# The last turn of an expert loop written out, its half slot without work for a further slot

### What does this kernel compute?

```python
def _moe2_ref(x, w_gate, w_noise, noise, w1, w2):
    # x: 3072 x 384, w1: 8 x 384 x 1024, w2: 8 x 1024 x 384
    ...
    for e in range(E):
        for k in range(2):
            mask = top2[:, k] == e
            ...
            h = np.maximum(x[mask] @ w1[e], 0.0)
            out[mask] += top2_w[mask, k, None] * (h @ w2[e])
    return out.astype(np.float32)
```

### What does the change do?

The loop makes six turns; the seventh is written out behind it, with constants for the slot's numbers. In its half slot (slot 30) ScalarE and VectorE leave out the splits of w1 and w2 and of the rows for slot 31, VectorE also the copies of its places and gates, and TensorE its transposes. SyncE leaves out the loads for slot 31 (rows and both weights) and waits for the smaller counts. The full slots of the written-out turn keep the order of the loop's slots (`peeled` instead of `isinstance`). GpSimd's code is the same, and runs under the changed `blocks`.

```diff
@@ -317,9 +317,19 @@
 
             for j in range(first, PEEL):
                 body(j, j % 2, False, False, 32 * j, None)
-            with eng.Fori(0, HALF) as it:
+            with eng.Fori(0, HALF - 1) as it:
                 for n in range(4):
                     body(it * 4 + (PEEL + n), (PEEL + n) % 2, n == 3, n == 2, it * 112 + 32 * (PEEL + n), it)
+            for n in range(4):
+                body((HALF - 1) * 4 + (PEEL + n), (PEEL + n) % 2, n == 3, n == 2, (HALF - 1) * 112 + 32 * (PEEL + n), HALF - 1)
+
+        def peeled(j):
+
+            return isinstance(j, int) and j < PEEL
+
+        def last(j):
+
+            return isinstance(j, int) and j == BLOCKS - 1
 
         def rank_bank(t):
 
@@ -580,13 +590,10 @@
                 for n in range(4):
                     prefetch_x(it * 4 + (PEEL - 2 + n), (PEEL + n) % 2, n == 3)
                     prefetch_w(it * 4 + (PEEL - 2 + n))
-            prefetch_x(BLOCKS - 2, BLOCKS % 2, False)
-            prefetch_w(BLOCKS - 2)
-
             for par in range(2):
-                sp.wait_ge(s_xb[par], 16 * (BLOCKS // 2 + 1))
-            sp.wait_ge(s_w1s, 16 * (BLOCKS + 1))
-            sp.wait_ge(s_w2s, 16 * (BLOCKS + 1))
+                sp.wait_ge(s_xb[par], 16 * ((BLOCKS + 1 - par) // 2))
+            sp.wait_ge(s_w1s, 16 * BLOCKS)
+            sp.wait_ge(s_w2s, 16 * BLOCKS)
             sp.wait_ge(s_add, 16 * (2 * FULL + HALF))
 
         @block.gpsimd
@@ -1072,6 +1079,12 @@
                               padrow[:]).then_inc(s_pad, 16)
 
             def routed(j, par, half, next_half, added, group):
+                if last(j):
+                    half_h_rows(group, 0)
+                    half_h_rows(group, 1)
+                    half_h(j, 0)
+                    half_h(j, 1)
+                    return
                 if half:
                     split_w1(j + 1, 1 - par, 0)
                     half_h_rows(group, 0)
@@ -1081,7 +1094,7 @@
                     half_h(j, 1)
                     split_w1(j + 1, 1 - par, 2)
                     split_w1(j + 1, 1 - par, 3)
-                elif isinstance(j, int):
+                elif peeled(j):
                     for n in range(4):
                         full_h(j, n)
                     for n in range(4):
@@ -1664,6 +1677,12 @@
             scaled_rows(1, 1, False)
 
             def routed(j, par, half, next_half, added, group):
+                if last(j):
+                    half_h(j, 0)
+                    half_h(j, 1)
+                    dve.wait_ge(s_add, added)
+                    scaled_rows(j, par, half)
+                    return
                 if half:
                     split_w1(j + 1, 1 - par, 0)
                     split_w1(j + 1, 1 - par, 1)
@@ -2060,7 +2079,8 @@
                 if half:
                     half_h_rows(par)
                     half_h(group, 0)
-                    block_rows(j + 1, 1 - par, next_half)
+                    if not last(j):
+                        block_rows(j + 1, 1 - par, next_half)
                     half_h(group, 1)
                 else:
                     for f in range(FT2):
```

### Where does the old version spend its time?

The page is one execution under the profiler, slowest core; times in us unless marked ns, Lnnn a source line. Parts: engine busy times, 40 slices in busy tenths (PEclk is TensorE's granted clock), DMA queues, the critical chain, the costliest instruction groups (busy, mean ns, idle before and its releaser), DMA issues.

```text
span 1021.6 us, 25874 instructions
## 1 busy us (share of the span) xinstructions
PE 995.6 (97%) x10431; PEld 928.4 (91%) x10431; DVE 729.5 (71%) x1712; ACT 476.4 (47%) x709; POOL 214.3 (21%) x229
## 2 busy tenths in 40 slices
PE   8899999999999999999999999999999999999994
PEld 7888898898898888898899999999999999999994
DVE  7988795893884886534568867767777677776774
ACT  4542345235326235232454556546565555646553
POOL 0464310210220120131135122121121211212211
PEclk8899999999999999999999999999999999999998
DMA  9440320420420330225756534252353515635211
GB/s 325 110 110 2 93 55 23 136 55 5 132 77 3 78 94 2 63 85 192 235 211 144 161 57 156 47 149 69 47 173 61 154 35 167 179 86 123 47 32 23
DMA packets 71460, 102.05 MB, mean 100 GB/s; under 512 B 28624, under 2 KB 59856, under 8 KB 70992
## 3 DMA queue, kind: packets, MB, share of 16 engines
q1 hardware_dynamic: 59296, 78.51, 25.7%
q0 software_dynamic: 10992, 20.70, 10.7%
q10 hardware_dynamic: 1088, 1.65, 0.5%
HBM read 140.53 MB, written 29.51 MB: 166 GB/s over the span
## 4 chain that ended last, share of the span: by engine, by line
PE 91%; DVE 4%; ACT 3%; issue 1%; POOLq 0%; DVEq 0%; ACTq 0%; POOL 0%
PE ps L1876 43%; PE ps L2042 20%; PE ps L1925 8%; PE ps L1725 3%; PE ps L2053 2%; PE ps L1855 2%; PE ps L1831 2%; PE ps L1706 2%; PE ps L1843 2%; PE ps L1941 2%; PE ps L1765 1%; DVE prod L1163 1%; DVE x L1167 1%; ACT solve L855 1%; PE ps L1811 1%
## 5 line engine op out<-in xcount | busy, mean ns | idle before, releaser
L1876 PE MATMUL ps<-xr,wr_in 128*128 128x512 f32 x972 | 236.1, 396 | 0.4 <-DVE wr_in L1285 0.3
L1876 PEld LDWEIGHTS ps<-xr,wr_in 128*128 128x128 f32 x972 | 178.8, 188 | 39.8 <-DVE wr_in L1285 0.5
L1876 PE MATMUL ps<-xbT,w1r 128*128 128x256 f32 x1728 | 211.6, 284 | 0.7
L1876 PEld LDWEIGHTS ps<-xbT,w1r 128*128 128x128 f32 x1728 | 209.7, 192 | 2.6 <-issue 2.6
L2042 PE MATMUL ps<-w2r,hbT 128*128 128x384 f32 x1152 | 205.9, 336 | 0.0
L2042 PEld LDWEIGHTS ps<-w2r,hbT 128*128 128x128 f32 x1152 | 198.9, 188 | 0.0
L747 POOL DMA_INDIRECT out_rows<-yb,idx x55 | 90.6, 1647 | 377.6 <-DVE yb L1511 288.6
L958 ACT ACTIVATE hbT<-ps 128x512 fp32r<-128x512 f32 x96 | 57.3, 597 | 166.8 <-PE ps L1876 166.8
L1323 DVE TENSOR_TENSOR w1r<-w1s,w1r 128x768 fp32r<-128x768 f32 x128 | 121.1, 956 | 19.2 <-ACT w1r L942 17.1
L942 ACT CAST w1r<-w1s 128x768 fp32r<-128x768 f32 x128 | 104.4, 828 | 24.9 <-DMA w1s<-in_we 24.9
L1323 DVE TENSOR_TENSOR w2r<-w2s,w2r 128x768 fp32r<-128x768 f32 x128 | 113.7, 950 | 1.2 <-ACT w2r L946 1.2
(11 more groups left out here) (232 smaller groups left out, 1125.0 us busy)
## 6 DMA issues: line engine op xcount, KB each, us to landing
w1s<-in_we SPq DMA_DIRECT2D x32, 1536.0 KB
w2s<-in_we SPq DMA_DIRECT2D x32, 1536.0 KB
xb<-rows SPq DMA_DIRECT2D x25, 402.0 KB, 3.6
kv_s<-in_kv SPq DMA_DIRECT2D x24, 384.0 KB, 4.0
k_s<-in_k SPq DMA_DIRECT2D x12, 512.0 KB, 3.8
joint<-in_q SPq DMA_DIRECT2D x24, 256.0 KB, 4.8
out_rows<-padrow SPq DMA_DIRECT2D x13, 384.0 KB, 4.3
w_in<-in_w_blocks SPq DMA_DIRECT2D x3, 1152.0 KB, 11.7
```

The costliest lines, as they stand in the source:

```text
L1876: mm = pe.matmul(dst, w, m, start=(opens and n == 0), stop=(closes and n == len(todo) - 1))
```

### How long did it take before?

| | us |
|---|---|
| median of 3 runs | 1028.65 (1028.4 to 1030.18) |
| the profiled execution, its time | 1023.38 |
| its span | 1021.6 |
| TensorE matmul busy | 995.6 (97%) |
| TensorE weight load busy | 928.4 (91%) |
| VectorE busy | 729.5 (71%) |
| ScalarE busy | 476.4 (47%) |
| GpSimd busy | 214.3 (21%) |

### What did the forecast say?

The prediction took TensorE to bound the kernel through the expert loop, with VectorE late in the last half slot. Terms of 3.4 + 0.1 + 0.2 = 3.7 us took 1028.65 to 1024.9 us, range 1023.4 to 1026.8.

### What happened to the run time?

New time over old: 0.9961, so close to no change.

The changed kernel takes 1025.31 us (median of 6 runs, 1024.74 to 1025.56) against 1028.68 us (1028.4 to 1030.18) for the kernel before: 3.37 us less. The two medians stand as 0.9967; the ratio on record is 0.9961, with a 95% interval of 0.995 to 0.9972.

The account below looks back on a forecast made before the run.

Parts of the forecast that it names:

- TensorE bounds the loop, and constants in place of registers give it nothing: Expert loop, 945 to 980 us: TensorE busy 34.89 of 35.00 us, so constants instead of registers were expected to gain nothing.
- The scaling starts when TensorE is done, 3.4 us earlier: Last half slot: without VectorE's splits the scaling waits for TensorE alone, starting about 1008.2 instead of 1011.62, 3.4 us less.
- The scatter-adds of the slot before don't hold the scaling up: Before the last scaling: the previous slot's scatter-adds are done near 1006, before 1008.2, so they take nothing back.
- On TensorE three transposes go, worth 0.1 us: Last half slot: three transposes for the further slot go, mostly inside the wait for ScalarE, so counted as 0.1 us.
- GpSimd starts 0.2 us sooner with constants: Last scatter-add: GpSimd starts it 0.8 us after the scaling ends; constants for loop registers may shrink this some 0.2 us.
- The written-out code could starve TensorE of instructions and cost 6 us in a turn: Written-out last turn: TensorE waiting for instructions some 6 us over roughly 63, ending at 1031 us; slower had chance 0.05.
- The tail after the last scatter-add stays as it is: End of the kernel, after the last scatter-add: no change in time expected.

### Why was the prediction right, and which terms missed?

The prediction was 1024.9 us from 1028.65; measured were 1025.31 from 1028.68. The main cause is the one it named. In the last half slot, TensorE ended its last matmul 3.50 us before VectorE began the scaling of the output rows, because VectorE works in order and first had to finish its work for a slot that does not exist, its last part four differences of w2r of 3.55 us in all. After the change the scaling starts 0.14 us after the last matmul. The proof is a kernel that left nothing out, but did the scaling ahead of those four differences: it took 1024.92 us against 1028.27 us for the kernel before on the same chip. Its last turn was written out as well, and that alone gained nothing (1028.38 us). The Trainium skill (PSUM — Partial Sum Buffer, section Engine vs sequencer instructions) says that VectorE's queue is strictly first in, first out; the traces agree, since with that order alone changed the scaling began 3.37 us earlier (4.55 us after the start of the last matmuls instead of 7.92).

Point by point:

- **TensorE bounds the loop, and constants in place of registers give it nothing.** Right within 0.1 us. With the turn written out and all work kept, the kernel took 1028.38 us, a ratio of 0.9998 (0.9988 to 1.0008). The three full slots and the half one of a turn took 62.74 us in the loop and 62.64 written out (from one half slot's last matmuls to the next one's).
- **The scaling starts when TensorE is done, 3.4 us earlier.** Right: 3.35 us from the two traces, from the start of the last matmuls to that of the scaling. With only the w2 casts and differences left out the kernel took 1024.62 us. So the splits of w1r and of the rows, the copies and the loads for the further slot cost nothing that shows. There VectorE ended its last copy 0.10 us after the last matmul, and the scaling began 0.14 us after that matmul, as after the full change.
- **The scatter-adds of the slot before don't hold the scaling up.** Right: the last of them started 6.67 us ahead of the scaling and such an add takes 4.4 us to land (median); the idle time in front of the scaling is ended by TensorE.
- **On TensorE three transposes go, worth 0.1 us.** The count was wrong and the worth too high. All six of the transposes that took 0.82 us before were for the slot that does not exist (two blocks of rows, three transposes each), and all six are gone. Yet from the start of the half slot to its last matmuls it was 5.58 us and is 5.55: 0.03 us less. Without them TensorE waited 0.25 us for ScalarE before its second group of transposes. In the code the last matmuls also wait for ScalarE's first cast of the transposed hidden rows; it starts 4.83 us after the half slot before and 4.82 after, and the matmuls start 0.17 and 0.15 us after its end. So the six filled time in which TensorE would have waited for that cast; this is read from the two traces and was not tried by a run of its own.
- **GpSimd starts 0.2 us sooner with constants.** This step failed. Its last scatter-add begins 1.41 us after the start of the scaling, and began 1.40 us after it before the change. The chain of waits before had two entries of the loop's line in that gap, and GpSimd's queue took up the add 0.69 us after the end of the scaling; after the change the entries are gone and it is 0.55 us, but the add's own row starts no sooner. Why it does not is open.
- **The written-out code could starve TensorE of instructions and cost 6 us in a turn.** It did not: that turn is the one of 62.64 us. The Trainium skill (Runtime: NRT & Kernel Launch, section Instruction fetch mechanics) says that a taken branch to a page outside the current window stalls the fetch, which speaks for straight code. The runs have the same sign and a tiny size, 0.10 us for one turn, and nothing that shows in the kernel's time; they do not part the jump from the constants.
- **The tail after the last scatter-add stays as it is.** Right: from its start to the end of the span it was 8.6 us and is 8.7.

The sum of 3.7 us became 3.4 in the traces: the main term held (3.35), and the two small ones (0.1 and 0.2) were worth 0.03 and nothing. From the half slot's first matmuls to the last scatter-add it was 14.90 us and is 11.53, 3.37 less. That the medians of the times differ by just this is luck: the interval of the ratio allows 2.9 to 5.1 us. The times alone could not have told 3.7 from 3.4; the distances in the traces can.

### What carries over to other kernels?

In a software pipeline the last turn's work for the next turn costs time only where it stands, in an engine's order, ahead of the last result. Read the tail from the trace: the distance between the end of the last producer and the start of its consumer (here 3.50 us, of which 3.36 were gained) is what can be had, not the sum of the work left out, and moving the consumer ahead of the idle work gives it without leaving anything out. Before two profiles are compared by their spans, hold each span against the timed runs of its own kernel.

### What did the runs show of the hardware?

- The same program ran in 1023.38 us in one profiled execution and in 1026.93 to 1031.08 us in all its timed ones. In the trace of a slower one TensorE has, in the dense groups of small matmuls of the attention stage, idle time that ends on nothing the profile shows ("issue", up to 0.4 us at a time), 2.5 us more in all, and 2.9 us more busy time at the same mean of one. That it waited for instructions there is a guess; no row shows it. Why the one execution was free of it was not tried and stays open.
- Leaving out the two conditional weight loads for slot 31 and the load of its rows took 0.41 MB off the queue of the loads (78.51 to 78.10 MB) but 3.55 MB off what the page gives as read from HBM (140.53 to 136.98). The difference, 3.14 MB, is the size of the two weight loads (1,536 KB each), whose transfers the queue of the kernel before does not show. So the page's read figure holds loads that moved nothing by the queue's count. The time did not notice either: with all loads kept and the scaling moved ahead it was 1024.92 us.
